# x's 16-bit halves made in attention and loaded turned by the experts; the feed-forward weights' maxima spread over the experts' steps

## The chip, the cores and the metric

The kernel runs on one core of a Trainium2 chip. The metric is the device time of one execution in microseconds (us). TensorE (PE) multiplies, VectorE (DVE), ScalarE (ACT) and GpSimd (POOL) compute element by element, and SyncE (SP) issues most DMAs. The engines run side by side, each its own instructions in order, and wait for one another on semaphores.

## The reference

Attention over mean-pooled keys and values, a mixture of experts that sends each token to one of eight, and a feed-forward layer:

```python
k_p = k.reshape(B, H, Sp, pool, D).mean(axis=3)        # B, H, S, D = 8, 8, 576, 64; pool = 8
v_p = v.reshape(B, H, Sp, pool, D).mean(axis=3)
scores = scale * np.matmul(q, k_p.transpose(0, 1, 3, 2))
attn = softmax(scores)                                  # sum + 1e-09
x = (attn @ v_p).transpose(0, 2, 1, 3).reshape(4608, 512)

logits = x @ w_gate                                     # 8 experts
e_idx = np.argmax(logits, axis=1)
gate_w = softmax(logits)[np.arange(N), e_idx]
eom = 1.0 / (1.0 + np.exp(-(x @ w_output_gate)))
for e in range(E):
    mask = e_idx == e
    out[mask] = gate_w[mask, None] * eom[mask, e, None] * (np.maximum(x[mask] @ w1[e], 0) @ w2[e])  # w1 512 x 1024

h = out @ w_in                                          # 512 x 2048
y = (h * (1.0 / (1.0 + np.exp(-h)))) @ w_out
```

## The kernel before

Every large float32 product is made of three float16 products: each operand is scaled by a power of two taken from its largest absolute value and split into a high half (rounded to float16) and a low half (the rest).

**Attention.** 36 tiles of 128 tokens, nine to each pair of batches (`r`, `j = divmod(n, 9)`). Every engine runs one loop over the tiles n, and the order inside the loop is written out by hand. TensorE in step n: `scores(n)` (ps_s), `queries_T(n + 1)` (ps_q), key or value transposes of the next chunk (ps_m), `outputs(n - 2)` (ps_x, probabilities times values and, by extra columns, the gate products), routing sums `places` in step 2 of each pair, `probs_T(n - 1)` (ps_p). VectorE in step n: `subtract_max(n)` (L870, L875), `rows_out(n - 2)` (L883 to L892: divides ps_x by the sums and writes x to xrow and the gate logits to lg), then at some steps `gates_in_place`, `choose` (step 1: best expert of each token of the pair before), `send_to` (step 2: place of each token; it ends with `based`, for which `keys_T` of step 3 waits), and from tile 29 on quarters of expert 0's weight maxima (L951). ScalarE copies queries, transposes and probabilities out and computes the exponentials. POOL pools keys and values and scatters xrow's rows, grouped by expert, to the DRAM tensor x_sorted (512 values, the token's number and its gate factor). When the last `based` is known, SP fills the padding rows of each expert (L446), and a barrier ends the stage.

**Experts.** The sorted rows are worked in tiles of 128, here 40. Steps m run as a software pipeline with the same hand-written order. TensorE in step m: h(m) = x(m) w1 (L1207, 24 matmuls), transposes of x(m + 1)'s halves (L1218, ps_xe), transposes of h(m - 1)'s halves (L1227, ps_te), y(m - 2) = h(m - 2) w2 (L1236, 24 matmuls). ScalarE: copy of hT, high halves of an expert's weights when one is due (L146), relu (h_sb, L1278), copy of xT (L1282), h's high half, x's high half (L1293). VectorE: y_sb of tile m - 3 (L1317), low halves of weights (L155), w_max of the next expert (L136), scales, x(m + 2)'s maximum (L1352) and scales, h's low half (L1358), x's low half (L1361). POOL loads x four tiles ahead (L1155), scatters y's rows (L1170) and reduces w_max over the partitions (L1148). SP only loads raw weights, 2 MB for w1 and 2 MB for w2 of each expert, as soon as the split of the expert before has freed the buffer. In the last, draining steps VectorE also makes 16 pieces of the feed-forward weights' maxima (io_max, L1308, 1024 elements a partition each).

**Feed-forward.** Nine groups of 512 tokens, 12 h and 12 o matmuls in turn; y's halves are turned by DMA (L1479). It starts after a barrier, with the scales of its weights out of io_max.

## Time and profile before

| | |
|---|---|
| median of three runs | 1543.17 us (1541.3 to 1544.02) |
| profiled execution, its own time | 1543.83 us |
| its span | 1542.2 us |
| mean granted TensorE clock | 0.972 |
| TensorE busy | 1430.0 us (93%) |
| VectorE busy | 789.5 us (51%) |
| ScalarE busy | 566.7 us (37%) |
| GpSimd busy | 218.9 us (14%) |
| attention, to the barrier | 0 to 241.3 us |
| experts | 241.3 to 772.2 us |
| feed-forward | 772.2 to 1542.2 us |

Times of single instructions come from the one profiled execution. A row of the timeline gives the start in us from the span's start, the length, the engine, the line of the kernel, the operation with its output and inputs, and how many were merged; in brackets stand the idle time of the engine before it and what ended it. "issue" is idle time in which the engine waited for nothing that the profile shows.

### The profile page before, as it was taken

To read this page: it belongs to the slowest core of one execution; us is meant where nothing else is said; L and a number is where in the kernel's file an instruction comes from. 1 tells how busy PE (TensorE), PEld (TensorE's weight loads), DVE (VectorE), ACT (ScalarE), POOL (GpSimd) and SP (SyncE) were. 2 spreads that over 40 slices of the span, in tenths; PEclk is the share of its full clock that TensorE was granted. 3 is DMA by queue.
4 is the path that set the end of the run, shared out by engine and by line. 5 is a ranking of instruction groups with operands and counts; after the bars stand their busy time and mean duration, and the time that the engine had idled before them with its cause. 6 is when DMAs were issued, how large, how long until landed. Compare 5 with 4: busy or idle time off the path is not lost. (4 is left out here: it accounts for less than half of the span.)

```text
span 1542.2 us, 26188 instructions
## 1 busy us (share of the span) xinstructions
PE 1430.0 (93%) x8037; PEld 760.1 (49%) x8038; DVE 789.5 (51%) x1364; ACT 566.7 (37%) x835; POOL 218.9 (14%) x328
## 2 busy tenths in 40 slices
PE   5999964899988999999779999999999999999998
PEld 4888862444444445555334444444444444444443
DVE  3666786775778673333665533324242424333322
ACT  2555442553445554333245332322222322222222
POOL 5876420111111211111100000000000000000000
PEclk9999986999999999999979999999999999999999
DMA  9877716341433411111112020202011020201000
GB/s 298 238 211 256 236 75 207 144 151 41 150 143 143 157 34 55 41 48 49 42 55 55 28 55 21 61 0 82 0 45 36 27 54 27 54 27 27 27 1 28
DMA packets 82696, 132.28 MB, mean 86 GB/s; under 512 B 37712, under 2 KB 45904, under 8 KB 80336
## 3 DMA queue, kind: packets, MB, share of 16 engines
q1 hardware_dynamic: 73040, 99.94, 20.5%
q0 software_dynamic: 9600, 31.63, 5.9%
q8 instruction: 31, 0.51, 0.1%
q14 instruction: 25, 0.20, 0.0%
HBM read 91.35 MB, written 31.81 MB: 80 GB/s over the span
## 5 line engine op out<-in xcount | busy, mean ns | idle before, releaser
L1555 PE MATMUL ps_o<-wo,act 128*128 128x512 f16 x1728 | 396.5, 379 | 0.8 <-DVE act L1704 0.8
L1539 PE MATMUL ps_hf<-yT,wi 128*128 (+1 forms) x1728 | 397.1, 380 | 0.0
L1689 DVE SCALAR_TENSOR_TENSOR act_f<-ps_hf,sig 128x512 f32<-128x512 f32 x144 | 99.5, 691 | 348.8 <-ACT sig L1598 348.8
L1555 PEld LDWEIGHTS ps_o<-wo,act 128*128 128x128 f16 x1728 | 168.9, 98 | 205.2 <-DVE act L1704 1.8
L1539 PEld LDWEIGHTS ps_hf<-yT,wi 128*128 128x128 f16 x1728 | 169.3, 98 | 202.5 <-issue 0.8
L1598 ACT ACTIVATE sig<-ps_hf,h_scale 128x512 f32<-128x512 f32 x144 | 98.9, 687 | 404.7 <-PE ps_hf L1539 404.7
L1207 PE MATMUL ps_he<-w,xT_e 128*128 x960 | 222.1, 390 | 26.3 <-ACT xT_e L1282 15.5
L1236 PE MATMUL ps_ye<-w,hT_e 128*128 x960 | 213.7, 379 | 1.3 <-ACT hT_e L1254 1.3
L1207 PEld LDWEIGHTS ps_he<-w,xT_e 128*128 128x128 f16 x960 | 94.5, 100 | 149.2 <-issue 46.2
L1704 DVE TENSOR_TENSOR act<-act_f,act 128x512 f16<-128x512 f32 x144 | 99.7, 692 | 107.5 <-ACT act L1616 107.5
L1236 PEld LDWEIGHTS ps_ye<-w,hT_e 128*128 128x128 f16 x960 | 92.3, 98 | 105.6 <-issue 1.8
L1616 ACT CAST act<-act_f 128x512 f16<-128x512 f32 x144 | 88.9, 617 | 119.8 <-DVE act_f L1689 119.8
L155 DVE SCALAR_TENSOR_TENSOR w<-raw,w_scale,w 128x2048 f32 (+1 forms) x32 | 74.0, 2352 | 29.9 <-ACT w L146 25.6
L680 PE MATMUL ps_x<-w 128*128 128x162 f32 (+4 forms) x480 | 83.4, 333 | 4.9 <-DVE xrow L889 4.3
L680 PEld LDWEIGHTS ps_x<-w 128*128 128x128 f32 (+1 forms) x480 | 74.1, 196 | 11.0 <-issue 5.5
L1278 ACT ACTIVATE h_sb<-ps_he 128x512 f32<-128x512 f32 x80 | 45.9, 591 | 85.7 <-PE ps_he L1207 83.7
L146 ACT ACTIVATE w<-raw,w_scale 128x2048 f32 (+1 forms) x32 | 62.3, 1994 | 40.9 <-DVEq L175 39.1
L1358 DVE TENSOR_TENSOR h<-h_sb,h 128x1024 f16<-128x1024 f32 x40 | 49.0, 1225 | 47.6 <-ACT h L1286 42.2
L1155 POOL DMA_DIRECT2D x_sb<-x_sorted x44 | 24.9, 566 | 316.0 <-DVE x L1361 275.0
L136 DVE TENSOR_REDUCE w_max<-raw 128x1 f32<-128x4096 f32 x14 | 61.2, 4414 | 6.9 <-issue 6.9
L1254 ACT COPY hT_e<-ps_te 128x1024 f32<-128x1024 f32 x40 | 40.0, 1001 | 66.0 <-PE ps_ye L1236 66.0
L521 POOL TENSOR_TENSOR raw<-raw 128x768 f32<-128x768 f32 (+1 forms) x42 | 59.1, 1406 | 8.6 <-DMA raw<-in_k 6.7
(212 smaller groups left out, 1198.1 us busy)
## 6 DMA issues: line engine op xcount, KB each, us to landing
raw<-in_moe_w SPq DMA_DIRECT2D x16, 2048.0 KB, 8.1
x_sb<-x_sorted POOLq DMA_DIRECT2D x44, 258.0 KB, 3.0
raw<-in_k SPq DMA_DIRECT2D x12, 768.0 KB, 11.0
raw<-in_v SPq DMA_DIRECT2D x12, 768.0 KB, 13.1
y_in<-y_rows SPq DMA_DIRECT2D x9, 1024.0 KB, 5.3
out<-o_sb SPq DMA_DIRECT2D x9, 1024.0 KB, 3.8
w<-in_q SPq DMA_DIRECT2D x8, 640.0 KB, 8.1
w<-in_q SPq DMA_DIRECT2D x8, 512.0 KB, 5.6
```

What stands on the lines that cost most here:

```text
L136: v.tensor_reduce(t.wmax[:, k:k + 1], t.raw[:, k, :], AX.X, ALU.max, apply_absolute_value=True).then_inc(t.wmax_done, 1)
L146: nc.scalar.activation(w[:, bass.ds(to + at, PIECE)], t.raw[:, k // 2, at:at + PIECE], ACT.Copy, scale=t.wscale[:, k // 2:k // 2 + 1]).the ...
L155: ins = v.scalar_tensor_tensor(w[:, bass.ds(to + (W_LEN + at), PIECE)], t.raw[:, k // 2, at:at + PIECE], t.wscale[:, k // 2:k // 2 + 1], w ...
L680: mm = m.matmul(ps_x[rows, bank, col:col + gs * GC], pT[:, cc * P + rows.start:cc * P + rows.stop], vop[r % 2][:, g0:g0 + gs, :].rearrange ...
L1207: mm = m_.matmul(ps_h[:, u, half, :], xT[u][:, (2 * c + xh) * P:(2 * c + xh + 1) * P], t.w1_16[:, bass.ds(at + (wh * W_LEN + c * F + half ...
L1236: mm = m_.matmul(ps_y[:, :], hT[:, (2 * c + hh) * P:(2 * c + hh + 1) * P], t.w2_16[:, bass.ds(at2 + (wh * W_LEN + c * DM), 512)], start=(c ...
L1539: mm = m.matmul(ps_h[:, f % 2, :], wi16[:, wh, c, f * P:(f + 1) * P], rows.rearrange("p (h j c s) -> p h j c s", h=2, j=GT, c=KC)[:, yh, : ...
L1555: mm = m.matmul(ps_o[:, j, :], act16[ah][f % 2][:, j * P:(j + 1) * P], wo16[:, wh, f, :], start=(f == 0 and ah + wh == 0), stop=(f == FC2 ...
L1598: a.activation(sig[f % 2][:], ps_h[:, f % 2, :], ACT.Sigmoid, scale=h_scale[:, bass.ds(g % 2, 1)]).then_inc(sig_done, 1)
L1616: a.copy(act16[0][f % 2][:], act_f[f % 2][:]).then_inc(high_done, 1)
L1689: v.scalar_tensor_tensor(act_f[f % 2][:], ps_h[:, f % 2, :], DOWN, sig[f % 2][:], ALU.mult, ALU.mult).then_inc(act_done, 1)
L1704: v.tensor_tensor(act16[1][f % 2][:], act_f[f % 2][:], act16[0][f % 2][:], ALU.subtract).then_inc(low_done, 1)
```

## The change

Attention: `rows_out` writes x as float32 to a buffer of its own (xs), already multiplied by a power of two. That factor comes from the largest absolute pooled value of the batch, since no attention output is larger: `value_part` and `value_max` on VectorE, `spread_value_max` on TensorE (a 128-column matmul that spreads it over the partitions) and `value_scale` on VectorE, twice for each pair of batches. ScalarE makes the high half (`high_x`) and VectorE the low half (`low_x`), both into the bytes of xrow that held float32. The logits and the gate factor are multiplied back by `v_inv`.

Experts: SP loads each tile's halves with a transposing DMA from x_sorted straight into xT, in one hand-written order with the weight loads. The maximum, scales, halves, transposes and copies of x are gone. POOL loads only the token numbers and factors (`load_meta`). One piece of io_max, 512 elements a partition, is made in each of steps 4 to 35, and none in the draining steps.

```diff
@@ attention, GpSimd and TensorE
+                wait(pool, v_part_done, 3 * (r - 1) + j + 1)
                 g.tensor_tensor(vp[:, at, :], a[:, :, 0:D], a[:, :, D:2 * D], ALU.add).then_inc(vp_ready, 1)
         def queries_T(n):
             pe.wait_ge(qrow_ready, n + 1)
             wait(pe, qT_ready, n)
+            wait(pe, v_top_done, sum(scale_step(r, side) <= n - 2 for r in range(PAIRS) for side in range(2)))
+        def spread_value_max(r, side):
+            pe.wait_ge(v_max_done, 2 * r + side + 1)
+            pe.wait_ge(qT_ready, min(NTL, scale_step(r, side) + 2))
+            m.matmul(ps_q[:, 0:P], v_max[:].broadcast_to([P, P]), t.ident[:], start=True, stop=True).then_inc(v_max_ps, 1)
...
             if n == 2:
...
+                spread_value_max(0, 0)
+            if n < NTL and j == 0 and r >= 1:
+                spread_value_max(r, 0)
+            if n < NTL and j == 5:
+                spread_value_max(r, 1)
             if 1 <= n <= NTL:
                 probs_T(n - 1)
@@ attention, ScalarE
+        def high_x(n):
+            act.wait_ge(x_done, n + 1)
...
+            a.copy(x_halves(n)[0], xs[n % 2]).then_inc(x_high, 1)
             if n < NTL:
                 exponentials(n)
+            if n >= 3:
+                high_x(n - 3)
             if n + 2 < NTL:
                 gather_q(n + 2)
@@ attention, VectorE
-            link(v.tensor_scalar(sums, ps[:, :, :, GC - 1], 1e-9, None, ALU.add))
+            link(v.tensor_scalar(sums, ps[:, :, :, GC - 1], 1e-9, v_inv[:, col:col + 1], ALU.add, ALU.mult))
...
-            v.tensor_tensor(xrow[r % 2][:, j, 0:DM].rearrange("p (g h d) -> p g h d", g=2, h=4), ps[:, :, :, 0:D],
+            v.tensor_tensor(xs[n % 2].rearrange("p (g h d) -> p g h d", g=2, h=4), ps[:, :, :, 0:D],
                             over(parts, [P, 2, 4, D], 3), ALU.mult).then_inc(x_done, 1)
+        def low_x(n):
+            high, low = x_halves(n)
+            dve.wait_ge(x_high, n + 1)
+            v.tensor_tensor(low, xs[n % 2], high, ALU.subtract)
+        def value_part(r, j):
+            values_pooled(dve, r, j)
+            v.tensor_reduce(v_part[:, j:j + 1], vp[:, CHUNK * j:CHUNK * (j + 1), :], AX.XY, ALU.max,
+                            apply_absolute_value=True).then_inc(v_part_done, 1)
+        def value_max(r, side):
+            dve.wait_ge(v_part_done, 3 * r + 2 + side)
+            v.tensor_reduce(v_max[:], v_part[:, 0:2 + side], AX.X, ALU.max).then_inc(v_max_done, 1)
+        def value_scale(r, side):
+            dve.wait_ge(v_max_ps, 2 * r + side + 1)
+            v.tensor_reduce(v_top[:], ps_q[:, 0:P], AX.X, ALU.max).then_inc(v_top_done, 1)
+            dve.wait_ge(v_top_done, 2 * r + side + 1)
+            link(v.tensor_scalar(v_bits[:], v_top[:].bitcast(I32), EXP_MASK, None, ALU.bitwise_and))
+            link(v.tensor_scalar(v_bits[:], v_bits[:], 19 * ONE_EXP, None, ALU.max))
+            link(v.tensor_scalar(v_inv[:, 2 * r + side:2 * r + side + 1].bitcast(I32), v_bits[:], -(TOP + 3) * ONE_EXP, None,
+                                 ALU.add))
+            for a, b, inv in parts_of(i):
+                link(v.tensor_scalar(lg[:, a:b, :], lg[:, a:b, :], inv, None, ALU.mult))
...
+            for a, b, inv in parts_of(i):
+                v.tensor_scalar(meta[:, a:b, DM + 1], sums[:, a - j0:b - j0], inv, None, ALU.mult)
             if n >= 2:
                 rows_out(n - 2)
+            if n >= 3:
+                low_x(n - 3)
+            if n < NTL and j == 0 and r >= 1:
+                value_scale(r, 0)
+            if n < NTL and j == 5:
+                value_scale(r, 1)
             if n < NTL and j == 4:
                 gates_in_place(r, 2)
+                value_part(r, 2)
+                value_max(r, 1)
             if r + 1 < PAIRS and j in (7, 8):
                 gates_in_place(r + 1, j - 7)
+                value_part(r + 1, j - 7)
+                if j == 8:
+                    value_max(r + 1, 0)
@@ experts, SyncE
+        def load_x(i, u):
+            m = 2 * i + u
+            at = sp.value_load(t.x_at[0:1, bass.ds(m + 2, 1)], min_val=0, max_val=E * CAP)
+            wait(sp, h_ps, 2 * (m + 1))
+            sp.sem_inc(passed, 1)
+            sp.dma_start(xT[u][:].rearrange("p (c s) -> p c s", s=P), t.x_halves[bass.ds(at, P), 0:2 * DM],
+                         transpose=True).then_inc(x_in[u], 16)
+        def step(i, u, past, counted=True):
+            m = 2 * i + u
+            if past is None and alive(m, u, past, 2):
+                load_x(i, u)
+            if isinstance(m, int) and m == -1:
+                sp.wait_ge(t.wsplit_done, 1)
+                load_w1(t, sp, 1)
+                load_w2(t, sp, 1)
+            if past is None and steps(m, -1):
+                j = sp.value_load(t.split_job[0:1, bass.ds(m - 1, 1)], min_val=0, max_val=E)
+                with sp.If(j < E - 1):
...
+                    sp.wait_ge(t.wsplit_done, 2 * j + 2)
+                    sp.sem_inc(passed, 1)
+                    load_w2(t, sp, j + 1)
+                sp.sem_inc(passed, 1)
+            if past is None and steps(m):
+                j = sp.value_load(t.split_job[0:1, bass.ds(m, 1)], min_val=0, max_val=E)
+                with sp.If(j < E - 1):
...
+                    sp.wait_ge(t.wsplit_done, 2 * j + 1)
+                    sp.sem_inc(passed, 1)
+                    load_w1(t, sp, j + 1)
+                sp.sem_inc(passed, 1)
@@ experts, GpSimd
-            g.dma_start(x_sb[par][:], t.x_sorted[bass.ds(at, P), :]).then_inc(x_in[par], 16)
+            g.dma_start(meta[1 - u][:], t.x_sorted[bass.ds(at, P), DM:DM + 2]).then_inc(meta_in[1 - u], 16)
@@ experts, TensorE
-                pe.wait_ge(xT_ready, m + 1)
+                pe.wait_ge(x_in[u], 16 * (i + 1))
...
-            if past is None and alive(m, u, past, 1):
-                n = m + 1
-                pe.wait_ge(xlow_done, n + 1)
-                wait(pe, xT_ready, n)
-                for c in range(KC):
-                    for h in range(2):
-                        to = (2 * c + h) * P
-                        mm = m_.transpose(ps_x[:, to:to + P], x16[:, h, c * P:(c + 1) * P], t.ident16[:])
-                mm.then_inc(xT_ps, 1)
@@ experts, ScalarE
-                a.copy(xT[1 - u][:].bitcast(F32), ps_x[:].bitcast(F32)).then_inc(xT_ready, 1)
...
-                a.activation(x16[:, 0, :], x_sb[u][:, 0:DM], ACT.Copy, scale=xscale[:, 0:1]).then_inc(xhigh_done, 1)
@@ experts, VectorE
+        def part_max(i, u):
+            k = i - 2
+            part = (t.wi_raw[:, :, bass.ds(k * P, P)], t.wo_raw[:, bass.ds(k, 1), :])[u]
+            v.tensor_reduce(t.io_max[:, bass.ds(u * FC2 + k, 1)], part, AX.XY, ALU.max, apply_absolute_value=True)
-            if past is not None:
-                for piece in ((range(0, 5), range(5, 10)), (range(10, 16), ()))[past][u]:
-                    part_max(piece)
...
-                link(v.tensor_reduce(xtop[:], x_sb[u][:, 0:DM], AX.X, ALU.max, apply_absolute_value=True))
-                scale_from_max(link, v, xtop[:], xbits[:], xscale[:], xinv[:])
-                link(v.tensor_tensor(t.factor[:, bass.ds(n, 1)], x_sb[u][:, DM + 1:DM + 2], xinv[:], ALU.mult))
...
-                v.scalar_tensor_tensor(x16[:, 1, :], x_sb[u][:, 0:DM], xscale[:, 0:1], x16[:, 0, :],
-                                       ALU.mult, ALU.subtract).then_inc(xlow_done, 1)
+            if past is None and counted and (not isinstance(i, int) or i == 2):
+                part_max(i, u)
```

At the end of attention's loop ScalarE runs `high_x` of the last two tiles and the last `gate_exponentials` ahead of both high halves of expert 0's weights (before, one of them stood ahead), and VectorE runs the last `low_x` between the last `choose` and the last `send_to`.

## Rows read from the trace of the kernel before

**Rows 1.** Stretches: us; busy (count) of PE, PEld, DVE, ACT, POOL; clock, DMA.

```profile
71.50:119.50 48.00, 45.54 (x407) 40.63 (x407) 33.26 (x86) 24.61 (x45) 34.92 (x39) 0.93 0.79 249
...
167.00:217.60 50.60, 43.36 (x382) 38.78 (x380) 44.40 (x113) 21.73 (x40) 8.69 (x9) 0.94 0.39 149
...
299.70:764.20 464.50, 439.89 (x2658) 222.48 (x2655) 275.73 (x410) 205.32 (x280) 74.17 (x120) 0.99 0.26 92
```

**Rows 2.** Timeline of an undisturbed expert step: start, length, instruction.

```profile
731.66 0.61 PE L1218 MATMUL ps_xe<-ident,x 128*128 128x128 f16 x8
...
732.11 1.06 PE L1227 MATMUL ps_te<-ident,h 128*128 128x128 f16 x16
...
743.36 0.61 PE L1218 MATMUL ps_xe<-ident,x 128*128 128x128 f16 x8
```

**Rows 3.** Groups by line: busy us, mean ns | idle before, releaser.

```profile
L1704 DVE TENSOR_TENSOR act<-act_f,act 128x512 f16<-128x512 f32 x144 | 99.7, 692 | 107.5 <-ACT act L1616 107.5
...
L1352 DVE TENSOR_REDUCE xtop<-x_sb 128x1 f32<-128x512 f32 x42 | 28.6, 681 | 42.2 <-issue 41.6 <-DMA x_sb<-x_sorted 0.6
...
L1218 PE MATMUL ps_xe<-ident,x 128*128 128x128 f16 x328 | 25.5, 221 | 18.0 <-DVE x L1361 18.0
```

**Rows 4.** TensorE timeline, experts: four of the eight groups with waits.

```profile
326.04 5.35 PE L1207 MATMUL ps_he<-w,xT_e 128*128 x24 [2.72 <-ACT xT_e L1282]
...
429.88 7.26 PE L1207 MATMUL ps_he<-w,xT_e 128*128 x24 [5.34 <-DVE w L155]
...
510.55 7.88 PE L1207 MATMUL ps_he<-w,xT_e 128*128 x24 [3.77 <-ACT xT_e L1282]
...
561.98 5.35 PE L1207 MATMUL ps_he<-w,xT_e 128*128 x24 [1.94 <-ACT xT_e L1282]
```

**Rows 5.** Timeline of the same stage: low weight halves before 326.04.

```profile
322.64 4.62 DVE L155 SCALAR_TENSOR_TENSOR w<-raw,w_scale,w 128x2048 f32 x2 [2.43 <-ACT w L146]
```

**Rows 6.** Timeline, start of the experts to the first h.

```profile
241.35 4.61 DVE L155 SCALAR_TENSOR_TENSOR w<-raw,w_scale,w 128x2048 f16<-128x2048 f32 x2 [4.33 <-PEq L1800]
243.41 0.60 POOL L1155 DMA_DIRECT2D x_sb<-x_sorted  x1 [11.40 <-issue]
...
251.91 7.50 PE L1207 MATMUL ps_he<-w,xT_e 128*128 x24 [0.87 <-ACT xT_e L1282]
```

**Rows 7.** DMA issues: KB each, median us from issue to landing.

```profile
raw<-in_moe_w SPq DMA_DIRECT2D x16, 2048.0 KB, 8.1
x_sb<-x_sorted POOLq DMA_DIRECT2D x44, 258.0 KB, 3.0
...
y_rows<-y_sb,to POOLq DMA_INDIRECT x40, 2.8
...
yT<-y SPq DMA_TRANSPOSE x16, 3.9
```

**Rows 8.** Timeline, first w_max of the experts and what follows.

```profile
263.96 8.75 DVE L136 TENSOR_REDUCE w_max<-raw 128x1 f32<-128x4096 f32 x2 [0.57 <-issue]
...
279.29 0.17 DVE L110 TENSOR_SCALAR w_bits<-w_top 128x2 int32<-128x2 int32 x1 [3.01 <-POOL w_top L1148]
...
299.76 0.59 PE L1207 MATMUL ps_he<-w,xT_e 128*128 x2
```

**Rows 9.** Timeline, end of the experts.

```profile
766.04 0.98 POOL L1170 DMA_INDIRECT y_rows<-y_sb,to  x1 [3.35 <-DVE y_sb L1317]
772.24 13.75 SPq L1462 DMA_DIRECT2D y_in<-y_rows  x2
```

**Rows 10.** Timeline, attention, the tile after send_to.

```profile
88.34 0.87 PE L607 MATMUL ps_m<-ident,w 128*128 128x128 f32 x3 [1.72 <-DVE base L945]
```

**Rows 11.** Timeline, a short attention tile.

```profile
102.10 0.17 DVE L883 TENSOR_SCALAR sm<-ps_x 128x8 f32<-128x8 f32 x1 [1.14 <-PE ps_x L680]
...
102.54 1.11 PE L659 MATMUL ps_s<-w 64*128 64x72 f32 x16
...
103.46 0.37 DVE L892 TENSOR_REDUCE lg<-lgm 128x16 f32<-128x128 f32 x1
```

More of the change, by code:

```diff
@@ L214, in attention @@
     vpT = arena(1, CHUNK * P)[0:D, :]
+    xs = [arena(1, DM) for u in range(2)]
     zrow = arena(1, XW)
@@ L269, in attention @@
     w_part = sb("w_part", [P, 2, 4])
+    v_part = sb("v_part", [P, 3])
+    v_max = sb("v_max", [P, 1])
+    v_top = sb("v_top", [P, 1])
+    v_bits = sb("v_bits", [P, 1], I32)
+    v_inv = sb("v_inv", [P, 2 * PAIRS])
     ps_q = psum("ps_q", [P, 512])
@@ L354, in values_pooled, with scale_step, parts_of, x_halves @@
             engine.wait_ge(vp_ready, 3 * r + j)
+    def scale_step(r, side):
+        return TILES * r + MIX + 1 if side else max(2, TILES * r)
+    def parts_of(i):
+        r, j0, n = ROUTES[i]
+        spans = ((j0, min(MIX, j0 + n)), (max(MIX, j0), j0 + n))
+        return [(a, b, v_inv[:, 2 * r + side:2 * r + side + 1]) for side, (a, b) in enumerate(spans) if a < b]
+    def x_halves(n):
+        x16 = xrow[n // TILES % 2][:, n % TILES, 0:DM].bitcast(F16)
+        return x16[:, 0:DM], x16[:, DM:2 * DM]
     def whole(x, n):
@@ L1012, in _ @@
             if n == 2:
+                value_part(0, 0)
+                value_part(0, 1)
+                value_max(0, 0)
                 gates_in_place(0, 0)
                 gates_in_place(0, 1)
+                value_scale(0, 0)
             if 29 <= n < 33:
@@ L1040, in _ @@
         choose(PAIRS)
+        low_x(NTL - 1)
         send_to(PAIRS)
@@ L1069, in experts @@
     y_sb = sb("y_sb", [P, DM])
-    ps_x = psum("ps_xe", [P, KC * 2 * P], F16)
     ps_h = psum("ps_he", [P, 2, 2, 512])
@@ L1109, in rounds @@
                 for u in range(2):
-                    step(i, u, None)
+                    step(i, u, None, False)
             engine.sem_inc(passed, 1)
@@ L1176, in step @@
                 pool.sem_inc(passed, 1)
-            if past is None and alive(m, u, past, 4):
-                gather(i, u)
+            if alive(m, u, past, -1):
+                load_meta(i, u)
         rounds(pool, step)
         last = pool.value_load(t.more_rounds[0:1, 0:1], min_val=0, max_val=TT // 2 - LEAST) + LEAST
-        for u in range(2):
-            pool.wait_ge(x_in[u], (last + 2) * 16)
-            pool.sem_inc(passed, 1)
         pool.wait_ge(y_out, last * 32)
@@ L1190, in _, with step @@
         m_ = nc.tensor
-        def step(i, u, past):
+        def step(i, u, past, counted=True):
             m = 2 * i + u
@@ L1246, in _, with step @@
         a = nc.scalar
-        def step(i, u, past):
+        def step(i, u, past, counted=True):
             m = 2 * i + u
@@ L1278, in step @@
                     a.activation(h_sb[:, r], ps_h[:, u, half, :], ACT.Relu, scale=DOWN).then_inc(h_ready, 1)
-            if past is None and alive(m, u, past, 1):
-                act.wait_ge(xT_ps, m + 2)
-                wait(act, h_ps, 2 * m)
-                a.copy(xT[1 - u][:].bitcast(F32), ps_x[:].bitcast(F32)).then_inc(xT_ready, 1)
             if past is None and alive(m, u, past, 0):
@@ L1286, in step @@
                 a.copy(h16[:, 0, :], h_sb[:]).then_inc(hhigh_done, 1)
-            if past is None and alive(m, u, past, 2):
-                n = m + 2
-                act.wait_ge(xscale_done, n + 1)
-                wait(act, xT_ps, n)
-                act.sem_inc(passed, 1)
-                a.copy(t.ids[:, bass.ds(n, 1)], x_sb[u][:, DM:DM + 1])
-                a.activation(x16[:, 0, :], x_sb[u][:, 0:DM], ACT.Copy, scale=xscale[:, 0:1]).then_inc(xhigh_done, 1)
         rounds(act, step)
@@ L1299, in _, with step @@
         v = nc.vector
-        def part_max(k):
-            if k < 2 * BLK:
-                part = t.wi_raw[:, :, k * F2 // (2 * BLK):(k + 1) * F2 // (2 * BLK)]
-            else:
-                r0 = (k - 2 * BLK) * FC2 // (2 * BLK)
-                part = t.wo_raw[:, r0:r0 + FC2 // (2 * BLK), :]
-            v.tensor_reduce(t.io_max[:, k:k + 1], part, AX.XY, ALU.max, apply_absolute_value=True)
-        def step(i, u, past):
+        def part_max(i, u):
+            k = i - 2
+            part = (t.wi_raw[:, :, bass.ds(k * P, P)], t.wo_raw[:, bass.ds(k, 1), :])[u]
+            v.tensor_reduce(t.io_max[:, bass.ds(u * FC2 + k, 1)], part, AX.XY, ALU.max, apply_absolute_value=True)
+        def step(i, u, past, counted=True):
             m = 2 * i + u
```

83 lines of the change are left out of this document (34 added, 49 removed).

## The prediction, on record before the result

> **What bounds the kernel now.** I read the stretches first. The feed-forward stage is half of the span and runs none of the changed code. In the experts' steady part TensorE is busy 439.9 of 464.5 us. In one pair of batches of attention (48.0 us) TensorE is busy 45.5 and VectorE 33.3, but in the last attention stretch VectorE has 44.4 of 50.6 [rows 1]. So TensorE sets the pace, and in attention VectorE is close behind. Then I read an undisturbed expert step (what a transpose holds TensorE for), the idle times ahead of TensorE's groups (who makes it wait), the experts' first steps and their end, and the tiles of attention where VectorE has no gap.
>
> **Experts, steady steps: the transposes.** ps_xe to the next ps_xe is 11.70 us, ps_xe to ps_te is 0.45 us (731.66 to 732.11) [rows 2]. The eight transposes are pipelined, so 0.45 us is what they hold TensorE for. Of the 41 sets (328 transposes [rows 3]) 36 lie after 299.7: 36 x 0.45 = 16.2 us. The Trainium skill gives a transpose about 275 ns in one kernel's context ("TensorE: Matmul & The Clock Gate", "Part 4: PE-mode transpose"); by that the 36 sets would be worth 79 us, and the interval of this trace says otherwise.
>
> **Experts, steady steps: the stalls.** Between 326.04 and 561.98 TensorE waits eight times ahead of a group, from 2.72 to 1.94 us, 21.6 in total, and two groups run partly at the low clock (7.26 and 7.88 us for 24 matmuls that take 5.35): 4.4 us more [rows 4]. Five of the waits are h matmuls that wait for ScalarE's copy of xT, which stands behind the high weight halves; with xT filled by DMA an h group starts when the y group ends. Two are for x's low half on VectorE: gone. The 5.34 is the wait for the low weight halves, behind a late VectorE. What is late next is h's low half, which ps_te wants one h group (5.35 us) later. In the step of 326.04 the h group could have started at 323.3, so ps_te asks at 328.7; the low weight halves end at 322.64 + 4.62 = 327.3 [rows 5] and h's low half, 1.2 us long, at 328.5. That just fits, if the step before did not leave VectorE late. VectorE loses, per step, a maximum (0.68), a difference of 512 elements (0.7) and five scalar instructions of up to 0.17 [rows 3, 8], 2.2 us; it gains one part_max of 512 elements, which the trace doesn't show: the maximum of 512 elements of x is the nearest row, 0.68. Three heavy steps in a row (scales and split, second split, w_max) still cost VectorE about 35 us against TensorE's 33.8. So I leave 1 us for each of seven splits: 7 us stay. Bounds: 2 (hidden), and 26 (all waits only change their names).
>
> **Experts, first steps.** Now x(0) is gathered, scaled, split, transposed and copied before the first h at 251.91, 10.6 us into the stage [rows 6]. After, SP issues x(0) about when POOL issued its gather (243.4). A turned load from DRAM is not in the trace; nearest are 3.0 us for the same rows straight and 3.9 for a turned 512 KB from SBUF [rows 7]. I take 3.5 (3 to 8): h(0) at 247. It takes 7.50 us today [rows 6], its start at the low clock; with no transposes ahead of it I take 8.2, to 255.2; h(1) to 260.4. VectorE does expert 0's second low halves right after the first, at 246, so expert 1's w2 is loaded from 251 on. But x(2) now stands behind 4 MB of weights in SP's queue, and I have it at 264: TensorE waits 3 us; h(2) to 269.2, then ps_te(1) and y(0) to 275.4, h(3) to 280.6. VectorE's first w_max, which ends at 272.7 today, ends at 267.7; POOL's reduction takes 6.6 us (272.7 to 279.3) [rows 8], the scales to 275.3, high halves to 279.2, low to 282.2, h's low half to 283.4 (2.8 us of waiting for ps_te), y(1) to 289.5. So the h group at 299.76 comes 10.3 us earlier (bounds 5 and 13).
>
> **SP's queue.** It issues x and weights in one order now. x is issued after the h group of step m and wanted at the start of step m + 2: (11.25 - 5.3) + 11.25 = 17.2 us. A weight load ahead of it takes 8.1 [rows 7], and 8.1 + 3.5 fits. A weight load waits behind x's condition, which is met before VectorE frees the raw buffer. POOL loses its 258 KB gathers and gets a load of two words per row, used two steps on: nothing waits for it.
>
> **Experts, the end.** VectorE is in io_max pieces until the stage ends; the last scatter is issued from 766.04 to 767.02 and lands 2.8 us after; the next stage starts at 772.24 [rows 7, 9]. With the maxima made earlier the stage ends with the scatter, near 769.5: -2.8 us.
>
> **Attention.** Per tile VectorE gets low_x; nearest row 0.69 us (512 elements, f32 minus f16) [rows 3]. Per pair: three maxima of 192 elements (between 0.15 and 0.68: 0.35), two of a few elements (0.15), two value_scale (a maximum of 128 elements 0.3, three scalars of 0.17, gaps: 0.9) and the scalings (0.6): 3.8 us. Together 36 x 0.69 + 4 x 3.8 = 40 us, 10 a pair against 14.7 us in which VectorE is idle [rows 1]: most is covered by its wait for ps_x, and three places are bare.
> - choose and send_to. In those tiles VectorE has no gap worth naming, and TensorE waits 1.72 us for `based` at 88.34 [rows 10]. Ahead of `based` come three low_x (2.1), value_scale (0.9) and scalings (0.7), less a gap of 0.8: +2.9 us. Twice, as the third is in the next item: 5.8.
> - From 167 on, with w_part maxima between, VectorE is idle 6.2 us in 50.6 [rows 1], some of it in slivers; I count 4.2. Eight low_x 5.7, value_scales and parts 2.8, scalings 1.8: 10.3, so +6.1; and +1 for the last low_x ahead of the last send_to.
> - value_scale. queries_T waits for v_top. VectorE has it 1.73 (rows_out, 102.10 to 103.83) + 0.7 + 0.3 after ps_x; TensorE is there after probabilities and scores (103.65) and the spread, 1.9 us [rows 11]. 0.8 each, five of the eight outside the items above: 4.0.
> Sum +17. ScalarE gets one copy per tile, 0.7 at most, and is busy 24.6 of 48 [rows 1]: hidden. If all cover is gone: +40; if only the last stretch is bare: +7. The experts start after SP's pad writes, which follow `based`, so all of it reaches them.
>
> **Sum**, against the profiled execution's own 1543.8 us (0.7 above the median of the runs): -16.2 transposes, -21.6 -4.4 + 7 stalls and clock, -10.3 first steps, -2.8 end, +17 attention = -31.3: 1512.5.
>
> **Rivals.**
> - Attention bare: everything added to VectorE is in chains that TensorE waits for, +40 instead of +17: 1535.5. For it, VectorE would be 90% busy (43.3 of 48); against, it waits 14.7 us of 48 now.
> - Stalls renamed: ps_te waits for h's low half as long as h waited for xT. -16.2 -2.8 -6 (first steps) + 17 = -8: 1535.8. For it, VectorE is the longer chain over three heavy steps; against, its step gets 1.5 us shorter.
> - Slower: the turned load from DRAM takes longer than its window. It eats the gain from about 18 us a load on; each us beyond 17.2 costs 38 over the steps, so at 20 us 2.8 x 38 - 31 = +75: 1619. For it, no such load is in the trace. Against, twice the bytes are turned within 3.9 us from SBUF [rows 7].
> - Transposes at full price: 328 x 0.221 = 72.5 us [rows 3] instead of 18.5: 1458.5. The 0.45 us interval speaks against it. The Trainium skill's section named above points its way.
> - The first two together: 1559; each at two thirds, near 1544.
>
> **Numbers.** 0.2% is 3 us, about what a measurement of this kernel can tell from no change. Chances: forecast 0.62, attention bare 0.12, stalls renamed 0.12, slow load 0.06, full-price transposes 0.01, the first two together 0.07 (0.03 of it near 1544). Range 1494 (attention +7, 2 us of stalls, first steps -12) to 1536, which takes in the first two rivals. Faster 0.87, same 0.03, slower 0.10.
>
> **What would show it.** No ps_xe; an undisturbed step of 11.25 us; no h group waiting for ScalarE, and ps_te idle under 1.5 us a split; the first h 5.6 us into the stage; x landing in 3 to 4 us; the experts' stage starting 17 us later, with TensorE idle for v_top and `based`; the feed-forward starting when the last scatter lands. I am wrong if x lands late, or if attention's delay is over 30 us.

## The result and the profile after

The changed kernel takes 1521.09 us (median of four runs, 1516.51 to 1522.72), the kernel before 1542.24 us beside it (1540.8 to 1544.02). The ratio is 0.9858, 95% interval 0.9842 to 0.9874: 21.9 us (1.4%) faster, where 31.3 were forecast. The profiled execution, the longest of the four, took 1522.72 us with a span of 1521.1.

The span falls in three parts. Attention ends 32.4 us later: VectorE's first low weight halves start at 273.73, before at 241.35 [rows 6]. The experts take 476.65 us instead of 530.89, 54.2 less. The feed-forward starts at 750.38 instead of 772.24 [rows 9] and takes 0.8 us more. 32.4 - 54.2 + 0.8 = -21.0.

The experts' stage in three stretches, of the kernel before (start to the fifth h group, to the last h group, to the next stage), and then of the changed kernel:

```profile
241.35:299.76 58.41, 41.11 (x233) 20.18 (x234) 44.40 (x62) 24.31 (x34) 7.49 (x10) 0.84 0.42 147
299.76:738.18 438.42, 416.37 (x2521) 211.10 (x2520) 258.63 (x389) 198.79 (x271) 70.01 (x113) 0.98 0.27 95
738.18:772.24 34.06, 23.46 (x137) 11.38 (x135) 24.60 (x28) 6.47 (x9) 5.13 (x8) 0.94 0.14 47
```

```profile
273.73:321.97 48.24, 37.74 (x192) 18.22 (x193) 33.45 (x21) 18.02 (x18) 5.01 (x6) 0.87 0.57 167
321.97:718.77 396.80, 394.65 (x2242) 195.09 (x2241) 201.49 (x174) 157.38 (x164) 81.64 (x112) 1.00 0.37 105
718.77:750.38 31.61, 23.01 (x129) 10.89 (x127) 4.46 (x5) 5.28 (x6) 5.75 (x9) 0.95 0.13 42
```

The stretches got 10.2, 41.6 and 2.45 us shorter (columns as in [rows 1]). In the middle one TensorE now has 2.15 us of 396.80 idle, at full clock. An undisturbed step of the changed kernel, beside [rows 2], then its few waits left in the experts, beside [rows 4]:

```profile
594.55 5.34 PE L1312 MATMUL ps_he<-w,xT_e 128*128 x24
599.73 1.06 PE L1323 MATMUL ps_te<-ident,h 128*128 128x128 f16 x16
600.62 5.34 PE L1332 MATMUL ps_ye<-w,hT_e 128*128 x24
605.80 5.34 PE L1312 MATMUL ps_he<-w,xT_e 128*128 x24
```

```profile
278.49 12.84 PE L1312 MATMUL ps_he<-w,xT_e 128*128 x48 [9.40 <-DVE w L155]
...
294.60 5.35 PE L1312 MATMUL ps_he<-w,xT_e 128*128 x24 [2.38 <-DMA xT_e<-x_sorted]
...
314.57 1.89 PE L1323 MATMUL ps_te<-ident,h 128*128 128x128 f16 x16 [3.37 <-DVE h L1424]
...
436.73 5.35 PE L1312 MATMUL ps_he<-w,xT_e 128*128 x24 [1.49 <-DVE w L155]
```

A step is 605.80 - 594.55 = 11.25 us. After 321.97 one h group waits over 0.4 us, for low weight halves; and none for ScalarE or for x. The DMA issues of the changed kernel, beside [rows 7]:

```profile
raw<-in_moe_w SPq DMA_DIRECT2D x16, 2048.0 KB, 8.6
...
xT_e<-x_sorted SPq DMA_TRANSPOSE x42, 3.3
meta<-x_sorted POOLq DMA_DIRECT2D x40, 1.0 KB, 2.0
```

The end of its experts' stage, beside [rows 9]; the next stage starts 2.77 us after the last scatter's issue ended:

```profile
739.17 5.35 PE L1332 MATMUL ps_ye<-w,hT_e 128*128 x24 [1.58 <-DVE y_sb L1402]
...
746.61 1.00 POOL L1278 DMA_INDIRECT y_rows<-y_sb,to  x1 [3.65 <-DVE y_sb L1402]
750.38 0.39 SPq L1526 DMA_DIRECT2D y_in<-y_rows  x1
```

**Attention** of the changed kernel, two stretches of the length of one pair of batches, beside [rows 1] (columns as there):

```profile
119.00:167.00 48.00, 40.45 (x357) 36.52 (x357) 40.26 (x101) 25.00 (x46) 29.75 (x31) 0.93 0.80 242
167.00:217.00 50.00, 43.18 (x374) 38.01 (x372) 42.17 (x104) 26.17 (x49) 24.21 (x29) 0.90 0.57 188
```

TensorE has 7.6 us of 48 idle in the first, where it had 2.5; VectorE is 40.3 busy instead of 33.3. The delay of a tile's subtract_max against before grows from pair to pair: +5.5 us at tile 9, +11.6 at 18, +19.1 at 27, +30.8 at 35. Three of the waits on TensorE's timeline there, beside [rows 10] and [rows 11]:

```profile
97.40 0.87 PE L632 MATMUL ps_m<-ident,w 128*128 128x128 f32 x3 [2.59 <-DVE base L1021]
...
138.21 0.63 PE L669 MATMUL ps_q<-ident,w 128*128 128x128 f32 x4 [2.49 <-DVE v_top L959]
...
226.10 1.09 PE L669 MATMUL ps_q<-ident,w 128*128 128x128 f32 x4 [3.63 <-DVE v_top L959]
227.12 5.38 PE L706 MATMUL ps_x<-w 128*64 128x162 f32 x24
```

```profile
170.12 3.04 PE L706 MATMUL ps_x<-w 128*64 128x162 f32 x24
```

queries_T waits for v_top seven times, 0.59 to 3.63 us, 11.1 in total. After the longest of these waits ps_x takes 5.38 us, where the same form takes 3.04 in another tile (second fence): the granted clock from 227.00 to 232.50 is 0.55, so much of it runs at the low clock.

Waits are not all of the delay. Over the whole of attention TensorE is idle 46.8 us before the change and 68.0 after it, 21.2 more, and busy 194.6 and 205.7, 11.2 more. Of these 11.2, 3.9 are the new spread matmuls; most of the rest is in instructions that are there in both kernels and take longer in the changed one, where the mean granted clock in attention is 0.90 instead of 0.93. The largest such group, ps_x, before and after, and the spread (busy us, mean ns of one):

```profile
L680 PE MATMUL ps_x<-w 128*128 128x162 f32 (+4 forms) x480 | 83.4, 333 | 4.9 <-DVE xrow L889 4.3 <-DVE w L901 0.5
```

```profile
L706 PE MATMUL ps_x<-w 128*128 128x162 f32 (+4 forms) x480 | 88.2, 348 | 3.6 <-DVE w L936 3.6
...
L736 PE MATMUL ps_q<-ident,v_max 128*128 128x128 f32 x16 | 3.9, 333 | 0.0
```

### The profile page after: what moved, and what is told of

It is laid out like the page before. It is cut to its first block, busy times and chain, and to the rows that moved or that the text cites. A ratio compares the mean times of both kernels' runs of the same rounds, so it can differ in the third digit from the quotient of the medians.

```text
span 1521.1 us, 25659 instructions
## 1 busy us (share of the span) xinstructions
PE 1415.9 (93%) x7725; PEld 749.9 (49%) x7726; DVE 746.0 (49%) x1192; ACT 535.6 (35%) x746; POOL 234.4 (15%) x324
## 4 chain that ended last, share of the span: by engine, by line
PE 49%; DVE 1%; DMA 0%; ACT 0%; issue 0%; DVEq 0%; ACTq 0%
PE ps_hf L1603 24%; PE ps_o L1619 24%; DMA y_in<-y_rows 0%; PE ps_tf L1585 0%; PE ps_tf L1576 0%; DVE ymax L1723 0%; DVE o_sb L1775 0%; DVE act L1768 0%; DVE act_f L1753 0%; ACT sig L1662 0%; ACT act L1680 0%; DVE y L1809 0%; ACT y L1703 0%; DVEq L1865 0%; DVE ytop L1737 0%
## 5 line engine op out<-in xcount | busy, mean ns | idle before, releaser
L1312 PE MATMUL ps_he<-w,xT_e 128*128 x960 | 215.9, 382 | 13.9 <-DVE w L155 10.9
L706 PE MATMUL ps_x<-w 128*128 128x162 f32 (+4 forms) x480 | 88.2, 348 | 3.6 <-DVE w L936 3.6
L1278 POOL DMA_INDIRECT y_rows<-y_sb,to x40 | 52.4, 1311 | 221.3 <-DVE y_sb L1402 219.4
L706 PEld LDWEIGHTS ps_x<-w 128*128 128x128 f32 (+1 forms) x480 | 77.8, 205 | 10.6 <-ACT w L825 4.1
L1402 DVE TENSOR_SCALAR y_sb<-ps_ye,meta,w_unit 128x512 f32<-128x512 f32 x40 | 32.3, 807 | 82.5 <-PE ps_ye L1332 68.3
```

Of the source, the lines that this page charges most:

```text
L706: mm = m.matmul(ps_x[rows, bank, col:col + gs * GC], pT[:, cc * P + rows.start:cc * P + rows.stop], vop[r % 2][:, g0:g0 + gs, :].rearrange ...
L1312: mm = m_.matmul(ps_h[:, u, half, :], xT[u][:, (xh * KC + c) * P:(xh * KC + c + 1) * P], t.w1_16[:, bass.ds(at + (wh * W_LEN + c * F + hal ...
```

## The experiments

The change and twelve kernels, each against the kernel before on the same chip. The last column is the difference of the ratio from the changed kernel's 0.9858, times 1543 us. Each ratio is uncertain by 0.0013 to 0.0028, 2 to 4 us, and with the change's own 2.5 us the last column by 3 to 5 us. By the bare medians early v_top, no halves and fixed scale are 8.5, 16.5 and 11.3 us below the change; some of the expectations below use these figures.

| kernel | median us (range) | ratio, 95% interval | against the change |
|---|---|---|---|
| the change | 1521.09 (1516.51 to 1522.72) | 0.9858, 0.9842 to 0.9874 | |
| early v_top | 1512.59 (1511.59 to 1516.16) | 0.9818, 0.9795 to 0.9842 | -6.2 |
| no halves | 1504.63 (1503.68 to 1508.3) | 0.9762, 0.9739 to 0.9785 | -14.8 |
| fixed scale | 1509.75 (1509.07 to 1511.06) | 0.9796, 0.9771 to 0.9822 | -9.6 |
| maxima at the end | 1522.67 (1518.81 to 1527.45) | 0.988, 0.9853 to 0.9908 | +3.4 |
| one input | 1513.6 (1512.4 to 1516.05) | 0.9812, 0.9798 to 0.9825 | -7.1 |
| neither | 1493.44 (1491.74 to 1497.75) | 0.9688, 0.9671 to 0.9706 | -26.2 |
| low_x first | 1528.95 (1527.26 to 1532.21) | 0.9908, 0.9893 to 0.9924 | +7.7 |
| halves later | 1514.7 (1513.1 to 1515.72) | 0.9814, 0.9801 to 0.9828 | -6.8 |
| transposes back | 1531.98 (1531.39 to 1535.15) | 0.9935, 0.9922 to 0.9949 | +11.9 |
| low_x first, high_x first | 1511.89 (1508.21 to 1512.99) | 0.9793, 0.978 to 0.9807 | -10.0 |
| low_x on GpSimd | 1512.3 (1511.48 to 1513.03) | 0.9799, 0.9786 to 0.9812 | -9.1 |
| the same with short additions | 1510.45 (1504.52 to 1510.85) | 0.9789, 0.9766 to 0.9811 | -10.6 |

("The same" in the last row is low_x first, high_x first.) Theory A was that VectorE's added work stands in chains TensorE waits for; theory B, that it is mostly the round trip of the values' maximum, which ends with TensorE waiting for v_top.

### Early v_top

```diff
+            if n < NTL and (j == 5 or j == 0 and r >= 1):
+                value_top(r, int(j == 5))      # v_top's maximum alone; value_scale keeps the rest
             if n >= 2:
                 rows_out(n - 2)
```

> The changed kernel, but VectorE reads the spread value maximum (v_top) ahead of rows_out instead of behind low_x; nothing is left out. TensorE waits 11.1 us in all for v_top in the changed kernel. Theory A (VectorE's added work is in chains that TensorE waits for, wherever it stands): the work only changes places, so 2 to 4 us come back of the attention stage's 32 us delay. Theory B (the round trip TensorE, VectorE, TensorE for v_top is the main price): 10 us or more come back, and no TensorE group waits for v_top.

Measured: 6.2 us, between the two, and uncertain by 4.4, which reaches both. One of the seven waits for v_top is left:

```profile
214.87 0.63 PE L669 MATMUL ps_q<-ident,w 128*128 128x128 f32 x4 [1.33 <-DVE v_top L959]
```

So 11.1 us of waits, and what the clock lost behind them, were worth about 6: part of them came back as waits for VectorE's subtraction (w L923, up to 1.07 us) and for the gate columns (w L976, up to 1.77).

### No halves, fixed scale, and neither

The code here is shortened; `...` stands for arguments or lines left out.

```diff
-            v.tensor_tensor(xs[n % 2]...,  ps[:, :, :, 0:D], over(parts, [P, 2, 4, D], 3), ALU.mult)
+            v.tensor_tensor(x_halves(n)[0]..., ps[:, :, :, 0:D], over(parts, [P, 2, 4, D], 3), ALU.mult)
...
-                high_x(n - 3)
-                low_x(n - 3)
```

> The changed kernel without high_x and low_x: rows_out writes the high half straight out of PSUM, and the low half is left at zero, so x has 11 bits of mantissa only. VectorE loses 36 x 0.68 = 25 us and ScalarE 36 x 0.6. Theory A: 18 us or more of the 32 come back. Theory B: 5 to 10 us, as v_top's wait stays but comes 0.7 us sooner each time.

```diff
-                value_part(...); value_max(...); spread_value_max(...); value_scale(...)
...
-                spread_value_max(...)           # on TensorE; queries_T's wait for v_top goes too
...
+        link(v.memset(v_inv[:], 2.0 ** -15))
```

> The changed kernel with a fixed power of two for x's scale: no value_part, value_max, spread and value_scale, and no wait for v_top; the scale is a constant and not worked out of the values. VectorE loses about 11 us. Theory A: 6 to 9 us come back. Theory B: 15 us or more, as the eight round trips go.

Measured: 14.8 and 9.6 us, uncertain by 4.3 and 4.6. Theory B is out: the halves weigh more than its 5 to 10, the scale less than its 15. Theory A's figures (18 or more, 6 to 9) lie within the uncertainty.

> Both additions to attention's VectorE work are left out together: no 16-bit halves made by ScalarE and VectorE (the multiplication writes 16 bits, the low halves are zero) and no scale of the values (a constant). The experts' part is as changed. Theory 'VectorE's added work is all of attention's delay': the experts' stage starts at 241 to 244 us as before the change, and the total is 1488 to 1493. Rival 'something else is in it' (ScalarE's extra copy, TensorE's spread matmul, the wider row writes): 8 us or more of the delay stay, 1499 or more. Alone, leaving out the halves gave back 16 us and leaving out the scale 11 us; a sum of 27 would give about 1494.

Measured: 26.2 us, 1493.44. Attention ends at 246.5, 5.1 us later than before the change and 2.5 later than the theory had it. TensorE is busy 194.5 us in it at a mean granted clock of 0.93, as before the change, so the longer busy time above goes with the two additions. The middle stretch is nearly that of before again:

```profile
119.00:167.00 48.00, 44.87 (x402) 40.07 (x401) 33.73 (x89) 24.74 (x44) 34.42 (x40) 0.93 0.77 233
```

The delay that is left grows only around choose and send_to: against before it is -0.5 us at tile 10 and +1.1 at 12, +0.9 at 19 and +2.2 at 22, +2.0 at 28 and +4.1 at 32. What the experiment keeps there is the scaling of the logits and of the gate factors by v_inv, and TensorE's waits for VectorE's `chosen` and `based` grow from 3.3 and 6.7 us before the change to 6.4 and 8.0, 4.4 together. So the "something else" is small, and most of it is VectorE's too.

### One input: the wait for GpSimd

low_x takes 0.68 us in 25 tiles and 0.79 to 2.32 in the other 11. The changed kernel around such a tile: GpSimd's pooling additions, VectorE's low_x between them, and then the group of all low_x (ns min/median/max of one).

```profile
174.15 1.82 POOL L545 TENSOR_TENSOR raw<-raw 128x768 f32<-128x768 f32 x1
176.04 1.32 POOL L545 TENSOR_TENSOR raw<-raw 128x384 f32<-128x384 f32 x1
```

```profile
174.89 1.62 DVE L944 TENSOR_TENSOR w<-w 128x512 f16<-128x512 f32 x1
```

```profile
L944 DVE TENSOR_TENSOR w<-w x18: 676/684/2322, 46.1 to 203.3; 128x512 f16<-128x512 f32 x18
L944 DVE TENSOR_TENSOR xrow<-w,xrow x18: 675/681/2201, 103.5 to 258.5; 128x512 f16<-128x512 f32 x18
```

low_x ends at 176.51, 0.54 us after the addition it met (175.97; the expectation below has 0.68 for this), and GpSimd's next one, 1.00 us long elsewhere, takes 1.32. rows_out's multiplication of the same 512 elements (one input in PSUM, one in SBUF, output in SBUF) takes 0.68 us in all 36 tiles, though it meets additions as well. All 36 low_x take 33.7 us, 9.2 over 36 x 0.68.

```diff
-            v.tensor_tensor(low, xs[n % 2], high, ALU.subtract)
+            v.tensor_reduce(sink[:], xs[n % 2], AX.X, ALU.max)
```

> low_x's subtraction (two tensors read from SBUF) is replaced by a maximum over the same 512 elements of xs (one tensor read, 0.68 us in the rows of before); the low halves are left zero. Everything else is as in the changed kernel. In the profile of the changed kernel 11 of the 36 low_x take 0.79 to 2.32 us instead of 0.68, each of them while GpSimd is inside a long addition, and end 0.68 us after that addition does: 9.2 us in all. Theory 'lock' (an instruction of VectorE with two inputs in SBUF waits for GpSimd's running one): all 36 take 0.68 us, and 5 to 9 us come back, to 1512 to 1516. Rival 'length alone' (the long ones cost nothing because VectorE would have waited for ps_x anyway, or their length has another cause such as the f16 output): the total stays within 2 us of the changed kernel's, 1519 to 1523.

Measured: 7.1 us, and the group of the new instruction is

```profile
L945 DVE TENSOR_REDUCE sink<-w x36: 668/676/681, 45.4 to 249.4; 128x1 f32<-128x512 f32 x36
```

The theory of a lock fits: same length alone, same place, and none is held up; the rival ("length alone", 1519 to 1523) is out. The maximum lacks the second input and also the 512 outputs, and this experiment does not tell them apart; but rows_out's multiplication writes as many outputs to SBUF and is never held up. That low_x writes 16-bit numbers and the multiplication 32-bit ones is not tested. The Trainium skill has the lock as a rule ("GPSIMD Engine Reference", "Key points"): GpSimd shares its SBUF interfaces with VectorE, and contends with VectorE's instructions that run in a 2-port perf mode or have two inputs in SBUF. The trace agrees for two inputs in SBUF (1.62 against 0.68 us above).

### Where the halves stand in the order

```diff
 (halves later, with the early v_top; ScalarE, then VectorE)
                 copy_pT(n - 1)
+            if n >= 3:
+                high_x(n - 3)
...
+            if n >= 3:
+                low_x(n - 3)
             if n < NTL and r >= 1 and j == 1:
                 choose(r - 1)
```

> The maximum v_top stands ahead of rows_out, high_x stands behind copy_pT on ScalarE, and low_x behind value_scale, gates_in_place and value_part, ahead of choose. Nothing is left out. Theory 'chain' (low_x delays gates_in_place, value_part and v_max, which TensorE waits for): 2 to 4 us beyond the early v_top alone, 1508 to 1511. Theory 'total work': no change from the early v_top alone, 1511 to 1514.

Measured: 6.8 us, what the early v_top gives alone. The place of low_x within the second half of the step makes no difference that can be told from the noise, as the theory "total work" had it (1511 to 1514; 1514.7 measured).

```diff
 (low_x first, with the early v_top)
+            if n >= 3:
+                low_x(n - 3)
             if n >= 2:
                 rows_out(n - 2)
-            if n >= 3:
-                low_x(n - 3)
```

> The maximum v_top stands ahead of rows_out (as in the first experiment), and low_x(n - 3) stands ahead of rows_out(n - 2), where VectorE waits for ps_x, instead of behind it. Nothing is left out. Theory 'cover': low_x then runs in that wait (0.7 to 2 us in most tiles) and the next subtract_max no longer stands behind it; beyond the 7 to 8 us of the early v_top come 4 to 9 more, 1503 to 1508. Rival 'no real gap' (the wait for ps_x only moves, VectorE's total work sets the pace): within 2 us of the early v_top alone, 1510 to 1514; with the lock, rows_out can also be held back by a long low_x, which could make it slower than that.

Measured: 14 us slower than the early v_top alone, outside the figures of either theory. The timeline of this kernel has the cause:

```profile
159.98 0.68 ACT L839 ACTIVATE w<-w 128x576 f32<-128x576 f32 x1
160.57 0.60 ACT L832 CAST w<-w 128x512 f16<-128x512 f32 x1
...
161.21 0.69 DVE L944 TENSOR_TENSOR w<-w 128x512 f16<-128x512 f32 x1 [1.26 <-ACT w L832]
```

high_x of the same tile stands behind exponentials(n) on ScalarE, which waits for this step's subtraction. Moved forward, low_x meets a high half not yet made, and rows_out waits behind it; over the 36 tiles VectorE waits 27.0 us for high_x. The next kernel also moves that, and these waits shrink to 4.5 us:

```diff
+            if n >= 3:
+                high_x(n - 3)
             if n < NTL:
                 exponentials(n)
```

> As the version with low_x ahead of rows_out, but with high_x(n - 3) ahead of exponentials(n) on ScalarE. In that version low_x waited 1.26 to 1.31 us in the tiles looked at for high_x, which stood behind exponentials(n), and the total was 1529. Theory 'cover after all' (without that wait low_x fits in the idle time ahead of rows_out): faster than the early v_top alone, 1503 to 1509. Rival 'rows_out is on the chain' (TensorE's next ps_x waits for rows_out to read the bank, so that anything ahead of it costs): 1514 to 1524, with TensorE waiting for w L936 in the profile.

Measured: 10.0 us and 1511.89, between the figures of the two theories. It is 3.8 us beyond the early v_top by the ratios, which is within their uncertainty (4.2). So cover ahead of rows_out is at most a small part of what a low_x costs, and whether there is any isn't shown; TensorE now waits 8.8 us for w L936 in ten places (4.3 in three with the early v_top alone), as the rival had it.

### low_x on GpSimd, and shorter additions

```diff
 (GpSimd; with the early v_top, 4 buffers for xs; VectorE's low_x gone)
+        def low_x(n):
+            high, low = x_halves(n)
+            pool.wait_ge(x_high, n + 1)
+            g.tensor_tensor(low, xs[n % 4], high, ALU.subtract).then_inc(x_low, 1)
```

> The early v_top, and all 36 low_x on GpSimd instead of VectorE, between its poolings and scatters, with four buffers for xs instead of two. Nothing is left out. VectorE loses 36 x 0.68 us and with it the waits of 9 us for GpSimd's long additions. Theory 'VectorE's chain, own time and lock': most of what leaving the halves out gave back (16 us) on top of the early v_top (7): about 1499 to 1505, faster than every version so far that computes everything. Rival 'GpSimd becomes late': it is busy 71 of 135 us in the middle and gets about 1.2 us per tile, and its poolings are on TensorE's way to keys_T and values_T; then TensorE waits for kp and vp and the total is 1512 or more.

Measured: 9.1 us, 2.9 beyond the early v_top and within the uncertainty, not the 8 to 13 expected. VectorE lost 34 us of low_x, but its busy time in attention fell only from 207.3 (early v_top alone) to 189.7 us: its other instructions got longer. GpSimd, now later, runs where `choose` stands (VectorE and GpSimd of this kernel, then the group of these scalings in the changed kernel, ns min/median/max of one):

```profile
135.28 3.00 DVE L1018 TENSOR_SCALAR lg<-lg,v_inv 128x64 f32<-128x64 f32 x2
135.31 1.16 POOL L577 TENSOR_TENSOR xrow<-w,xrow 128x512 f16<-128x512 f32 x1
136.42 2.87 POOL L546 TENSOR_TENSOR raw<-raw 128x768 f32<-128x768 f32 x2
```

```profile
L988 DVE TENSOR_SCALAR lg<-lg,v_inv x9: 241/247/261, 88.1 to 256.6; 128x64 f32<-128x64 f32 x4, 128x80 f32<-128x80 f32 x3, 128x32 f32<-128x32 f32 x1, 128x48 f32<-128x48 f32 x1
```

Two scalings of the logits, 0.25 us each in the changed kernel, take 3.00: an instruction that takes one tensor from SBUF to SBUF can be held up as well. Which of its features does it, no run separates; rows_out's multiplication, also with one input and its output in SBUF, is not held. TensorE waits 3.99 us ahead of the routing sums at 141.90; all its waits ahead of these sums come to 14.9 us, against 7.0 with the early v_top alone. The total is the rival's (1512 or more), but not for its reason, as TensorE waits neither for kp nor for vp; neither theory had named this place.

```diff
 (GpSimd's additions, in the kernel with low_x and high_x first)
             for w in (KV // 2, KV // 4):
+                for at in range(0, w, KV // 4):    # 128 x 384 each, with a wait between
```

> The version with the early v_top, low_x ahead of rows_out and high_x ahead of exponentials(n), and in it GpSimd's first pooling addition of 128 x 768 (1.6 to 1.8 us) cut into two of 128 x 384 (1.0 us) with a wait between them. Nothing is left out. Theory 'lock': low_x then waits at most for the rest of an addition of 1.0 us, so none takes over 1.7 us (2.15 in the version without the cut), the sum of what they take over 0.68 us falls by a third or more, and the total is 2 to 4 us lower, 1508 to 1510. Rival 'more time on GpSimd costs more': its additions get 0.2 to 0.4 us longer each, 24 of them, more of low_x meets one, and the total stays at 1512 or rises.

Measured: 1510.45 us. The time can't be told from the version without the cut (0.9789 and 0.9793). The instruction's lengths can: the group of all low_x is

```profile
L946 DVE TENSOR_TENSOR w<-w x18: 681/788/1156, 42.7 to 190.7; 128x512 f16<-128x512 f32 x18
L946 DVE TENSOR_TENSOR xrow<-w,xrow x18: 679/687/1147, 93.7 to 243.4; 128x512 f16<-128x512 f32 x18
```

The longest takes 1.16 instead of 2.15 us, all 36 together 28.7 instead of 32.0. This is the lowest median of the versions that compute everything, 10.6 us below the change, but early v_top, halves later, high_x first and low_x on GpSimd lie within its uncertainty.

### Transposes back, and the maxima at the end

```diff
 (experts, TensorE, between the h group and ps_te)
+                for c in range(2 * KC):
+                    m_.transpose(ps_extra[:, c * P:(c + 1) * P], t.ident16[:], t.ident16[:])
```

> The changed kernel with eight transposes of 128 x 128 16-bit numbers added per expert step, at the place where the removed ones stood, from a constant into a bank that nobody reads; no load, split or copy comes with them. It prices what the removed transposes held TensorE for, without the chain through VectorE and ScalarE. Theory 'pipelined' (0.45 us a set, as in [rows 2]): an undisturbed step of 11.70 us instead of 11.25, and the total 17 to 19 us above the changed kernel's, near 1539. Rival 'full price' (0.221 us each): 40 x 1.77 = 71 us more. If the total rises by less than 10 us, part of the 0.45 us had been something else, such as the turn-over from the h group to ps_te.

Measured: 11.9 us, less than the 17 to 19 expected. In the profile the experts' stage grows by 14.0 (490.6 us), while the unchanged attention ends 5.0 us sooner than in the profile of the change. The step is

```profile
656.66 5.34 PE L1313 MATMUL ps_he<-w,xT_e 128*128 x24
661.84 0.61 PE L1319 MATMUL ps_extra<-ident 128*128 128x128 f16 x8
662.28 1.06 PE L1327 MATMUL ps_te<-ident,h 128*128 128x128 f16 x16
663.18 5.34 PE L1336 MATMUL ps_ye<-w,hT_e 128*128 x24
668.36 5.34 PE L1313 MATMUL ps_he<-w,xT_e 128*128 x24
```

11.70 us, so a set holds TensorE for 0.45. From the fifth to the last h group that makes 14.5 us (411.3 against 396.8); the five sets ahead of it cost nothing, as they fall into waits for x and for h's low half. "Full price" is out.

```diff
             if past is not None:
+                for piece in ((range(0, 5), range(5, 10)), (range(10, 16), ()))[past][u]:
+                    part_max(piece)
```

> The changed kernel with io_max's 16 pieces of 1024 elements back in the experts' draining steps; nothing is left out. My prediction gave the move 2.8 us: this kernel is then 2 to 3 us slower than the changed one, and its next stage starts when io_max ends. Rival: the pieces in steps 4 to 35 delay VectorE (0.7 us each) at the splits, so the move gains less than 1 us and this one is the same or faster.

Measured: +3.4 us by the ratios, uncertain by 4.9, and the intervals overlap. The profile of this kernel is clearer:

```profile
744.49 6.84 DVE L1393 TENSOR_REDUCE io_max<-wo_raw 128x1 f32<-128x1024 f32 x6
745.40 1.00 POOL L1278 DMA_INDIRECT y_rows<-y_sb,to  x1 [3.62 <-DVE y_sb L1405]
751.59 14.29 SPq L1530 DMA_DIRECT2D y_in<-y_rows  x2
```

The next stage starts 5.19 us after the last scatter's issue ended instead of 2.77, when VectorE is through: 2.4 us. By this the rival (less than 1 us) is out; the total alone could not say it.

## Why the prediction was right or wrong

The direction was right and the time lies within the range; the forecast was 8.6 us too low. One term, attention, was missed by 15.4 us in the profile, and its mechanism with it. That the total came as near as it did is in part luck: the experts' stage gave 5.9 us more than taken, which hid that much.

- **Transposes, -16.2.** Right in the size of a set. The step is 11.25 us, and putting the sets back gives 0.45 each in the steady part.
- **Stalls and clock, -26 + 7 = -19.** -25.9 measured. 35 steps from the fifth to the last h group went from 438.42 to 396.80 us; 438.42 - 35 x 11.70 = 28.9 us were waits and clock (I had counted 26), and 396.80 - 35 x 11.25 = 3.05 stay, where I left 7. One wait for low weight halves (1.49) is of the kind meant; ps_te doesn't wait once in this stretch, so 1 us a split was too much. The rival "stalls renamed" didn't come.
- **First steps, -10.3.** Right: -10.2. h(0) starts 4.76 us into the stage, where I had 5.6, and waits for w1's low halves, not for x; x(2) makes TensorE wait 2.38 (3 taken), the scales are through 32.6 us into the stage (34 taken), and ps_te waits 3.37 for h's low half (2.8 taken).
- **The turned load.** 3.3 us median to landing against 3.5 taken. The longest took 9.2, within its window of 17.2; only h(2) waited. The slow-load rival is out.
- **The end, -2.8.** -2.0 without the transpose set that is counted above, and 2.4 in the experiment. Right.
- **Attention, +17.** This step failed. It is +32.4 in the profile of the change and +30.1 and +27.4 in the profiles of the two experiments that leave attention as it is. I had named over 30 as the mark of being wrong here; the rival "attention bare" (+40) lies nearer than my sum in all three. By its terms:
  - "low_x 36 x 0.69": 0.94 each on average. The nearest row that I took [rows 3] reads the same kind of data with two inputs in SBUF as well, but in the feed-forward, where GpSimd does nothing. Without the holding up by GpSimd 7.1 us come back (uncertain by 3.2), and the prediction has no word of it although GpSimd was 35 of 48 us busy [rows 1].
  - "0.8 each" for v_top: 0.59 to 3.63, 11.1 in sum instead of 4.0 for five of them. In it are low_x of up to 2.20 us ahead of v_top and the low clock after the longest; getting v_top out of there gives about 6 us.
  - "most is covered by its wait for ps_x": that was the wrong picture of the steady tiles. The first pair, for which I had nothing, is 5.5 us late in the profile of the change (2.4 in the two others). Without halves and scale this cost is gone (26.2 us); with low_x moved into that wait at most a little of it (3.8, within the uncertainty). By the order of the program low_x and the value scale stand behind rows_out and ahead of the next subtract_max, so that they delay the exponentials and probabilities first and ps_x through them; that is a reading of the order, which no experiment takes apart.
  - TensorE's own time was put at nothing. It bounds attention, and it is busy 11.2 us longer there: 3.9 for the spread matmuls, which my sum had only as time that covers, and most of the rest at a lower granted clock (0.90 against 0.93), of which the sum has no term in attention.
  - The scalings in choose and send_to, 0.7 us a cluster in my sum, go with a delay that grows by 1.6, 1.3 and 2.1 us at the three clusters of the kernel without halves and scale, where attention is 5.1 us late in all.

Against the sum, in the profiles: attention 15.4 more than taken, the experts' stage shorter by 5.9 more than taken (54.2 instead of 48.3), the feed-forward 0.8 more: 10.3, and the profiled execution is 10.2 us over the forecast. The low end of the range, 1494, is also mis-added: the three terms named for it give 1495.8.

Open stays how the 14.8 us of the halves divide beyond the lock's 7, since the pieces of a loop with five engines don't add up (6.2 + 7.1 + the rest), and why the same attention code ends between 268.8 and 273.7 us in three profiles. They differ from tile 4 on, where low_x meets GpSimd's additions (2.32 us at 51.06 in the change), and all low_x together take 33.7, 32.8 and 29.0 us where attention is 32.4, 30.1 and 27.4 us late; that this chance meeting is the cause was only read from the traces.

## What to carry to other kernels

Do not take an engine's idle share as cover for work that is added to it. Here VectorE was idle 14.7 of 48 us, 10 us a pair were to be added, and most of that came through to TensorE; of three other places for low_x in VectorE's order none hid it clear of noise, and one cost 14 us because its input was not made yet. Put a price on the added waits' clock and on the added work of the engine that bounds, too. Before adding an instruction with two inputs in SBUF to VectorE, look at what GpSimd runs at that moment: the wait was up to 1.64 us beside additions of 1.8 us, and it shows as a longer instruction, not as idle time. Read the largest duration of a group, not only its mean.

## What the hardware showed that I had not expected

- VectorE's subtraction with two SBUF inputs takes 0.68 us alone and up to 2.32 us beside a GpSimd addition of 1.8 us; a maximum over one SBUF input takes 0.67 to 0.68 in the same places, and a multiplication with one input in PSUM and one in SBUF 0.68.
- A 128 x 64 scaling from SBUF to SBUF, one input, takes 0.25 us alone; two of them took 3.00 us beside GpSimd.
- Turned loads of x's halves from DRAM (128 rows of 1024 16-bit numbers) land 3.1 to 9.2 us after the issue, 3.3 in the median.
- TensorE's granted clock in attention fell with the added waits, from 0.93 to 0.90 in the mean, and the same 480 matmuls of ps_x took 88.2 us instead of 83.4; without the two additions they take 82.8 at 0.93.
